# Two mixture-of-experts layers behind a channel attention: weights of three experts loaded earlier, smaller last groups, a table on partitions, and a one-hot table laid out by columns

### Which function is being tuned?

```python
qn = q / (norm(q, axis=1) + 1e-06); kn = k / (norm(k, axis=1) + 1e-06)   # over the tokens
s = kn.transpose(0, 2, 1) @ qn / tau                                     # 256 x 256 per batch
x = (v @ softmax(s)).reshape(10112, 256)

# first layer: one expert per token
logits = x @ w_gate; e_idx = argmax(logits, axis=1)
gate_w = softmax(logits)[arange(N), e_idx]; eom = sigmoid(x @ w_output_gate)
out[mask] = gate_w[mask, None] * eom[mask, e, None] * (relu(x[mask] @ w1[e]) @ w2[e])

# second layer: (token, expert) pairs in falling order of logit
for idx in argsort(-(x @ w_gate).flatten()):
    tok, e = idx // E, idx % E
    if assigned[tok] >= 0 or counts[e] >= N // E: continue
    assigned[tok] = e; counts[e] += 1
out[mask] = relu(x[mask] @ w1[e]) @ w2[e]                                # D 256, F 1024
```

### Which lines change?

Four things change together. (1) The weights of experts 0, 1 and 2 are loaded between the batches, each after one of the chunks that stand within the first batch's softmax, expert 3 after tile 2, and their preparation begins in the last steps of that softmax. (2) The last seven tiles make a group of 4 and one of 3, where they were one group of 7. (3) The table of the 86 tiles is computed with one tile per partition, and turned or spread by three small TensorE operations, where every partition computed all 86 tiles before. (4) `to_slot` is laid out so that the 128 one-hot values of a tile are adjacent, with the compared number stored twice, side by side; the matmul reads a tile's column of weights from adjacent elements.

```diff
-NG = -(-NT // G)
+GROUP_AT = [*range(0, NT - 7, G), NT - 7, NT - 3, NT]
+NG = len(GROUP_AT) - 1
...
-    due = {1: 0, 2: 1, 8: 2, 14: 3, 24: 4, 35: 5, 39: 6, 53: 7}
+    due = {2: 3, 22: 4, 38: 5, 42: 6, 53: 7}
     prep = Pieces([(k, int(n)) for k, n in (s.split() for s in (
-        "scale 0", "scale 1", "scale 2", "split 0", "scale 3", "split 1", "scale 4", "split 2",
-        "split 3", "scale 5", "split 4", "scale 6", "split 5", "scale 7", "split 6", "split 7"))])
-    gates = {36 + 2 * n: n for n in range(EX)}
+        "scale 0", "scale 1", "split 0", "scale 2", "split 1", "scale 3", "split 2", "scale 4", "split 3",
+        "split 4", "scale 5", "scale 6", "split 5", "scale 7", "split 6", "split 7"))])
+    gates = {34 + 2 * n: n for n in range(EX)}
...
-        if j % G == 3 and j > G or j == NT:
-            order.append(("place", (j - 4) // G, 0))
-        if j == 33:
+            if g and jj == (3 if GROUP_AT[g + 1] - GROUP_AT[g] == G else 2):
+                order.append(("place", g - 1, 0))
+        elif j == NT:
+            order.append(("place", NG - 1, 0))
+        if j == 32:
...
-        for _ in range(0 if j < 4 or quiet else 1 if j < 33 else 1 + j % 2):
+        for _ in range(0 if quiet else 1 if j < 33 else 1 + j % 2):
             order.extend(prep.step())
...
         if s % 3 == 0:
             chunk(n)
             n += 1
+            weights(s // 3)
+        elif s > 6:
+            for _ in range(2):
+                order.extend(prep.step())
...
-        e.tensor_tensor(out=ge, in0=idx.unsqueeze(2).to_broadcast([P, NTS, SEG]),
-                        in1=seg_end[:, :].unsqueeze(1).to_broadcast([P, NTS, SEG]), op=ALU.is_ge).then_inc(
-                            s_dve, own.up())
+        e.tensor_scalar(seg_in, seg_end[:, :], part, None, ALU.is_lt).then_inc(s_dve, own.up())
...
-        e.tensor_reduce(out=row_f, in_=gc, axis=AX.X, op=ALU.add).then_inc(s_dve, own.up())
+        e.tensor_reduce(out=row_t, in_=seg_v, axis=AX.X, op=ALU.add).then_inc(s_dve, own.up())
...
+        e.transpose(bank[5][0:1, P:P + NTS], row_t[0:NTS, :], ident[0:NTS, 0:NTS]).then_inc(s_tile_ps, 1)
...
+        e.transpose(bank[4][0:1, P:P + NTS], wexp_t[0:NTS, :], ident[0:NTS, 0:NTS]).then_inc(s_tile_ps, 1)
...
+        e.matmul(bank[7][:, 128:128 + 2 * NTS], ones_f[:, :], inv_d.rearrange("p m i -> p (m i)"), start=True,
+                 stop=True).then_inc(s_tile_ps, 1)
...
-    to_slot = [r.take(P * n, F16).rearrange("p (s j) -> p s j", j=n)
+    to_slot = [r.take(n * P, F16).rearrange("p (j h two) -> p j h two", h=P // 2, two=2)
...
-                m = e.matmul(rb[:, B_LIST + b * 2 * TE:B_LIST + (b + 1) * 2 * TE], to_slot[i // HOT][:, :, i % HOT],
+                m = e.matmul(rb[:, B_LIST + b * 2 * TE:B_LIST + (b + 1) * 2 * TE],
+                             to_slot[i // HOT][:, i % HOT].rearrange("p h two -> p (h two)"),
                              valued[:, :, :, i].rearrange("p v t -> p (v t)"), start=(i == lo), stop=(i == hi - 1))
...
-            e.tensor_copy(part_f, slot_p).then_inc(s_dve, own.up())
+            e.tensor_copy(part_f, slot_p.unsqueeze(2).to_broadcast([P, NTS, 2])).then_inc(s_dve, own.up())
...
-            e.tensor_tensor(out=to_slot[b], in0=iota_s[:, :, 0:n],
-                            in1=part_f[:, b * HOT:b * HOT + n].unsqueeze(1).to_broadcast([P, P, n]),
+            e.tensor_tensor(out=to_slot[b],
+                            in0=iota_s.rearrange("p (h two) -> p h two", two=2).unsqueeze(1).to_broadcast(
+                                [P, n, P // 2, 2]),
+                            in1=part_f[:, b * HOT:b * HOT + n, :].unsqueeze(2).to_broadcast([P, n, P // 2, 2]),
                             op=ALU.is_equal).then_inc(s_hots, 1)
```

More of the change, by code:

```diff
@@ L51 @@
 XG = 3
-NG = -(-NT // G)
+GROUP_AT = [*range(0, NT - 7, G), NT - 7, NT - 3, NT]
+NG = len(GROUP_AT) - 1
+GROUP_OF = [g for g in range(NG) for _ in range(GROUP_AT[g], GROUP_AT[g + 1])]
 PLACE5 = EX - 3
@@ L135, in chunk, with weights @@
             order.append(("load", n + RING, 0))
+    def weights(n):
+        order.append(("w", n, 0))
+        prep.ready.add(n)
     def tile(j, quiet=False):
@@ L139, in tile @@
             order.append(("x", j, 0))
[L140 to L143, removed]
-        if j % G == 3 and j > G or j == NT:
-            order.append(("place", (j - 4) // G, 0))
-        if j == 33:
+            g, jj = GROUP_OF[j], j - GROUP_AT[GROUP_OF[j]]
+            if j == GROUP_AT[g + 1] - 1:
+                order.append(("route", g, 0))
+                if g + 2 < NG:
+                    order.append(("v", g + 2, 0))
+            if g and jj == (3 if GROUP_AT[g + 1] - GROUP_AT[g] == G else 2):
[3 more added lines that the diff above has]
+        if j == 32:
             order.extend(("gload", n, 0) for n in range(2))
@@ L157, in tile @@
         if j in due:
-            order.append(("w", due[j], 0))
-            prep.ready.add(due[j])
-        for _ in range(0 if j < 4 or quiet else 1 if j < 33 else 1 + j % 2):
+            weights(due[j])
+        for _ in range(0 if quiet else 1 if j < 33 else 1 + j % 2):
             order.extend(prep.step())
@@ L460, in program @@
     wexp_i = sb("wexp_i", [1, NTS], I32)
-    tile_inv = sb("tile_inv", [P, NTS])
-    tile_ginv = sb("tile_ginv", [P, NTS])
+    tile_invs = sb("tile_invs", [P, 2 * NTS])
+    tile_inv, tile_ginv = tile_invs[:, 0:NTS], tile_invs[:, NTS:2 * NTS]
+    tile_row0 = sb("tile_row0", [P, 1])
     ids = sb("ids", [P, NTS])
     r = Room(arena, VT0, AWORDS - TW)
-    ge, gc = (r.take(NTS * SEG).rearrange("p (i s) -> p i s", s=SEG) for _ in range(2))
-    row_f, exp_f, idx = r.take(NTS), r.take(NTS), r.take(NTS)
+    seg_in, seg_v = r.take(SEG), r.take(SEG)
+    of_e, inv_e = r.take(EX), r.take(2 * EX).rearrange("p (m e) -> p m e", m=2)
+    row_t, exp_t, wexp_t, inv_t = r.take(1), r.take(1), r.take(1), r.take(2)
+    inv_d = r.take(2 * NTS).rearrange("p (m i) -> p m i", m=2)
     L = arena[:, AWORDS - TW:AWORDS].rearrange("p (i e) -> p i e", e=EX)
@@ L500, in program @@
     slot_i, slot_t, slot_p = (r.take(NTS).bitcast(I32) for _ in range(3))
-    tile_f, part_f, index_i = r.take(NTS, F16), r.take(NTS, F16), r.take(NTS, F16)
+    tile_f, index_i = r.take(NTS, F16), r.take(NTS, F16)
+    part_f = r.take(2 * NTS, F16).rearrange("p (j two) -> p j two", two=2)
     pref_b = r.take(EX, BF16)
@@ L522, in program @@
     above_r = above.rearrange("p (i m) -> p i m", m=CAND)
-    iota_s = attn[:, 0:P * HOT // 2].bitcast(F16).rearrange("p (s j) -> p s j", j=HOT)
+    iota_s = attn[:, 0:P // 2].bitcast(F16)
     iota_t = Room(arena, VT0 - NTS * TE // 2, VT0).take(NTS * TE, F16).rearrange("p (t i) -> p t i", t=TE)
@@ L577, in program @@
     s_count_ps, s_tail, s_table = sem("s_count_ps"), sem("s_tail"), sem("s_table")
+    s_tile, s_tile_ps = sem("s_tile"), sem("s_tile_ps")
     s_xscaled, s_xT, s_xhigh, s_xlow, s_hid, s_hhigh, s_hlow, s_y, s_square2, s_yscale, s_x2split, s_row2, s_x2, s_L = (
@@ L607, in program @@
     order = first_stage()
-    group_n = lambda g: min(G, NT - g * G)
+    group_n = lambda g: GROUP_AT[g + 1] - GROUP_AT[g]
     xr_before = lambda g: 16 * sum(group_n(h) for h in range(g) if h % XG == g % XG)
@@ L687, in sync_program @@
                 if n >= 2:
-                    e.wait_ge(s_x_ps, (n - 1) * G)
+                    e.wait_ge(s_x_ps, GROUP_AT[n - 1])
                 e.dma_start(v_buf[n % 2].rearrange("p (k t) -> p k t", k=KC)[:, :, 0:m],
-                            vT.rearrange("(k p) t -> p k t", p=P)[:, :, n * G * P:n * G * P + m]).then_inc(
+                            vT.rearrange("(k p) t -> p k t", p=P)[:, :, GROUP_AT[n] * P:GROUP_AT[n] * P + m]).then_inc(
                                 t_v[n % 2], 16)
@@ L828, in tensor_program @@
                 j = n
-                xb, vb, jj = x_bank[j % 3], v_buf[(j // G) % 2], j % G
+                g = GROUP_OF[j]
+                xb, vb, jj = x_bank[j % 3], v_buf[g % 2], j - GROUP_AT[g]
                 if jj == 0:
-                    e.wait_ge(t_v[(j // G) % 2], 16 * (j // G // 2 + 1))
+                    e.wait_ge(t_v[g % 2], 16 * (g // 2 + 1))
                 if j >= 3:
@@ L869, in tensor_program @@
                  start=True, stop=True).then_inc(s_count_ps, 1)
+        e.wait_ge(s_tile, 1)
+        e.transpose(bank[5][0:1, P:P + NTS], row_t[0:NTS, :], ident[0:NTS, 0:NTS]).then_inc(s_tile_ps, 1)
+        e.wait_ge(s_tile, 2)
+        e.transpose(bank[4][0:1, P:P + NTS], wexp_t[0:NTS, :], ident[0:NTS, 0:NTS]).then_inc(s_tile_ps, 1)
+        e.wait_ge(s_tile, 3)
+        e.matmul(bank[7][:, 128:128 + 2 * NTS], ones_f[:, :], inv_d.rearrange("p m i -> p (m i)"), start=True,
+                 stop=True).then_inc(s_tile_ps, 1)
         w_at = {}
@@ L1111, in scalar_program @@
             elif kind == "x":
-                j, g = n, n // G
-                jj = j % G
+                j, g = n, GROUP_OF[n]
+                jj = j - GROUP_AT[g]
                 e.wait_ge(s_x_ps, j + 1)
```

(37 more changed lines are left out.)

### What does the profiler show before the change?

One profiled execution on the slowest core, in us unless ns is written; L12 is line 12 of the kernel. 1 busy time (PEld: TensorE's weight loads), 2 busy tenths in 40 slices (PEclk: granted clock), 3 DMA queues, 4 the chain that ended last, 5 costly groups with the idle time before them and its releaser, 6 DMA issues.

```text
span 1436.8 us, 29392 instructions
## 1 busy us (share of the span) xinstructions
PE 1241.1 (86%) x10357; PEld 1001.9 (70%) x10357; DVE 877.0 (61%) x2569; ACT 585.8 (41%) x1275; POOL 363.2 (25%) x370
## 2 busy tenths in 40 slices
PE   7789697269999999999999537878999999989997
PEld 6677585158888888888887324565758576768776
DVE  3535446846666666566645687868687878772222
ACT  4457458225555555555333102223333333323342
POOL 3305425611111111111111003131414141423331
PEclk9898898779999999999999757979999999998999
DMA  8676874324555555555211011212121212231110
GB/s 289 238 289 252 284 279 173 111 85 148 181 198 183 189 183 189 177 184 184 76 35 35 16 59 41 81 41 81 49 85 52 81 56 78 59 145 44 41 52 22
DMA packets 59705, 181.19 MB, mean 126 GB/s; under 512 B 8656, under 2 KB 22864, under 8 KB 56496
## 3 DMA queue, kind: packets, MB, share of 16 engines
q1 hardware_dynamic: 41328, 136.72, 27.7%
q0 software_dynamic: 11472, 31.24, 6.7%
q10 hardware_dynamic: 6768, 11.36, 2.1%
HBM read 128.38 MB, written 50.91 MB: 125 GB/s over the span
## 4 chain that ended last, share of the span: by engine, by line
PE 57%; DVE 15%; issue 3%; ACT 3%; DMA 1%; POOL 1%; POOLq 0%; ACTq 0%; SPq 0%; DVEq 0%
PE bank L925 15%; PE bank L901 14%; PE bank L986 12%; PE bank L968 9%; PE bank L1000 3%; DVE W L1821 2%; DVE arena L1796 2%; DVE arena L1619 2%; PE bank L888 1%; PE bank L1010 1%; PE bank L953 1%; DMA W<-rows_mixed,row_of 1%; ACT arena L1062 1%; ACT arena L1184 1%; ACT W L1236 1%
## 5 line engine op out<-in xcount | busy, mean ns | idle before, releaser
L901 PE MATMUL bank<-arena,W 128*128 128x256 f16 (+1 forms) x2256 | 243.0, 265 | 3.5 <-DVE arena L1542 3.5
L925 PE MATMUL bank<-W,arena 128*128 x2064 | 239.7, 276 | 0.0
L986 PE MATMUL bank<-W 128*128 128x256 f16 (+1 forms) x1920 | 234.2, 280 | 2.5 <-DVE W L1821 2.5
L901 PEld LDWEIGHTS bank<-arena,W 128*128 x2256 | 209.0, 99 | 30.4 <-issue 4.7
L968 PE MATMUL bank<-W 128*128 128x512 f16 (+1 forms) x1152 | 222.7, 346 | 1.7 <-DVE W L1821 1.2
L925 PEld LDWEIGHTS bank<-W,arena 128*128 128x128 f16 x2064 | 201.3, 98 | 29.9
L986 PEld LDWEIGHTS bank<-W 128*128 128x128 f16 (+1 forms) x1920 | 188.3, 104 | 25.3 <-DVE W L1821 2.7
L1577 DVE SCALAR_TENSOR_TENSOR arena<-bank,arena 128x512 f16<-128x512 f32 (+1 forms) x188 | 113.9, 639 | 129.9 <-ACT arena L1168 129.8
L1821 DVE SCALAR_TENSOR_TENSOR W<-bank,W 128x512 f16<-128x512 f32 (+1 forms) x192 | 110.7, 592 | 115.3 <-ACT W L1236 114.7
L2005 POOL DMA_INDIRECT out<-arena,W x80 | 83.5, 1044 | 324.7 <-ACT arena L1245 306.4
L968 PEld LDWEIGHTS bank<-W 128*128 128x128 f16 x1152 | 108.2, 99 | 81.6 <-issue 6.3
(11 more groups left out here) (281 smaller groups left out, 1563.7 us busy)
## 6 DMA issues: line engine op xcount, KB each, us to landing
arena<-w SPq DMA_DIRECT2D x64, 512.0 KB, 4.0
w_halves<-arena SPq DMA_DIRECT2D x32, 512.0 KB, 3.4
W<-w_halves SPq DMA_DIRECT2D x8, 2048.0 KB, 8.8
W<-w SPq DMA_DIRECT2D x6, 2048.0 KB, 14.1
arena<-rows_by_expert SPq DMA_DIRECT2D x39, 258.0 KB, 4.1
rows_mixed<-arena ACTq DMA_DIRECT2D x39, 258.0 KB, 3.2
arena<-vT SPq DMA_DIRECT2D x9, 1024.0 KB, 8.2
W<-q SPq DMA_DIRECT2D x14, 640.0 KB, 4.9
```

The lines of the kernel that those rows point to most:

```text
L901: m = e.matmul(bank[c // 2][:, (c % 2) * 2 * P:(c % 2) * 2 * P + n], expert_w(i, wl * KC * FF + k_ * FF + c * P, P), x16[:, (xl * KC + k_) ...
L925: m = e.matmul(y_bank(i, t)[:, 0:CE], h[:, a:a + P], expert_w(i, W2H + (2 * c + wl) * CE, CE), start=(c == 0 and wl == 0 and hl == 0), sto ...
L986: m = e.matmul(yb[0:rows, 0:C], h2[:, a:a + rows], wb[:, 2 * HW + (2 * c + wl) * C:2 * HW + (2 * c + wl + 1) * C], start=(c == 0 and hl == ...
```

### What were the times without the change?

| what | before |
|---|---|
| time, median of 3 runs | 1438.43 us (1434.4 to 1438.97) |
| time of the profiled execution | 1438.48 us |
| its span | 1436.8 us |
| TensorE matmuls busy | 1241.1 us (86%) |
| VectorE busy | 877.0 us (61%) |
| ScalarE busy | 585.8 us (41%) |
| GpSimd busy | 363.2 us (25%) |
| chain that ended last: TensorE, VectorE, issue, ScalarE | 57%, 15%, 3%, 3% |
| on that chain: the list matmuls (L1000) | 3% |
| on that chain: filling the one-hot table (L1796) | 2% |

### Faster or slower?

Faster: a run takes 1.0% less time than it did.

| | before | after |
|---|---|---|
| time, median | 1438.7 us (1434.4 to 1441.26, 4 runs) | 1423.09 us (1421.61 to 1424.69, 4 runs) |
| ratio after / before | | 0.9898, 95% interval 0.9882 to 0.9913 |
| time of the profiled execution | 1438.48 us | 1421.61 us |
| its span | 1436.8 us | 1419.9 us |
| from its start to the first counting matmul of the third stage | 811.96 us | 808.72 us |

The kernel became 1.0% faster. Of the 16.9 us between the two spans, 13.7 us lie in the third stage and 3.2 us ahead of it; the median time fell by 15.6 us.

What follows compares the result with a forecast made beforehand. The prediction took TensorE to bound the kernel where the change matters most, busy 318.02 of 340 us from 960 to 1300 us. Lists 17, table 3, small groups 1 and weights 3 sum to 24 us: 1414 us, range 1400 to 1430.

Steps and rivals of the forecast that it cites:

- the lists: Third stage, TensorE: 688 list matmuls with weights laid out by columns give back 23 us, of which 17 us counted.
- the table: End of first stage: wide table operations beside GpSimd's last fifteen scatters go, 22.4 us against 19.1 us undisturbed; 3 us.
- the small groups: End of first stage: the last full group is placed one tile earlier; 1 us.
- the weights: 230 to 262 us, ScalarE preparing weights while tiles wait: about eight preparation steps move to the front; 3 us.
- the yardstick for one matmul: Third stage, TensorE: a list matmul falls from 64 ns to about 30 ns, the cost of a counting matmul with adjacent weights.
- The share that reaches the end: Third stage: three quarters of TensorE's 23 us shorten the kernel, as VectorE's routing chain keeps its length; 17 us.
- The way to a slower kernel: VectorE's one-hot table comparisons, 1218 ns, fall to half rate, adding some 50 us; kernel about 1446 us; chance of slower 0.07.

### Why was the prediction right in its direction and summed too much?

The forecast was 1414 us with a range of 1400 to 1430 us; 1423.09 us lies in it, 9 us above the forecast. It summed 17 us from the lists, 3 us from the table, 1 us from the small groups and 3 us from the weights, 24 us in all; 15.6 us came. The range was wide enough to hold what these terms had wrong: a list matmul was priced too cheap after the change, and the weights and the small groups gave nothing that shows.

**The main cause, shown.** The kernel is faster because TensorE reads the weights of the 688 list matmuls from adjacent elements instead of elements 32 bytes apart (12 bytes in the last 6 of a list's 86 tiles). With that layout alone in the kernel before, the time was 1425.44 us against 1437.54 us (ratio 0.9921, 0.9895 to 0.9946); with all the other parts and the old layout it was 1433.23 us against 1434.63 us (0.999, 0.9973 to 1.0007), so the 7 us counted for those parts are ruled out (they lie between 3.9 us faster and 1.0 us slower). In the profiles a run of 32 such matmuls fell from 2.17 to 1.42 us, the sum of their busy time from 45.6 to 31.1 us, and the third stage from 624.8 to 611.2 us.

**The step that failed for the lists: the yardstick for one matmul.** The prediction took the counting matmul beside it (it counts tokens for the routing), whose weights are adjacent, and priced a list matmul with adjacent weights at the same 30 ns, from 64 ns. It became 40 ns: a run of 32 takes 1.42 us, a single small matmul 0.18 us, and (1.42 - 0.18) / 31 = 40 ns. So TensorE got 14.5 us back and not 23. The counting matmul was no fair measure, because the other operand differs: it passes 64 adjacent columns, while a list matmul passes 20 values that stand 172 bytes apart. With those 20 laid out side by side as well, in an otherwise unchanged copy of the changed kernel, a list matmul took 25 ns and the kernel 1412.26 us (0.9805, 0.9754 to 0.9856, against the kernel before). With only the values laid out so, and the weights still 32 bytes apart, a run of 32 took 2.15 us and the time did not move (1.0014, 0.9993 to 1.0036). So the two reads overlap and the slower one shows: 64 ns for the strided weights, 40 ns for the strided values, 25 ns with neither. The change took away the slower one, and the next one came to light.

The kernel before holds a third stride. The last part of its one-hot table is six tiles wide and not sixteen, so the weights of these tiles stand 12 bytes apart. In its trace, list matmuls with weights 32 bytes apart start 62 to 63 ns after one another (the 64 ns above are the same spacing, read from the length of a run), and the last six start 47 ns after one another in the middle, 45 to 52 ns in all eight lists; with the values side by side it is 47 ns as well. After the change, with the weights adjacent and the values 172 bytes apart, all of them start every 39 to 40 ns. The last run of a list, 16 tiles and then these six, shows it too: 22 matmuls at 64 ns would take 0.18 + 21 x 0.064 = 1.52 us, and it takes 1.46 us:

```profile
1280.19 1.46 PE L1000 MATMUL bank<-arena 128*128 128x20 f16 x22 [0.58 <-DVE arena L1796]
```

The Trainium skill bears on this: SBUF — State Buffer, in its section on the DMA port swizzle, says that SBUF is read in lines of 16 bytes and that each access that goes to a new line pays; TensorE: Matmul & The Clock Gate, in the section on fast weight load, says that 128 weights that are not float32 are read as four chunks of 32 columns. An estimate from both pages: 20 values in 40 ns are 2.0 ns for each new line, and 32 columns of a chunk at 2.0 ns are 64 ns, which is what the strided weights took. By the same estimate 32 columns 12 bytes apart span 384 bytes, 24 lines, and should take 48 ns; the trace has 47 ns. The runs agree in these three numbers; that they come about in this way is not shown by any run.

**The share that reaches the end: probably too careful.** Three quarters of TensorE's saving were counted, because VectorE's routing chain keeps its length. In the profiles before and after, 13.7 of 14.5 us arrived. But the third stage takes 622.2 to 624.8 us in the four profiles with the lists as before, and 611.2 and 611.7 us in the two where the weights alone are adjacent: between 10.5 and 13.7 us arrive, 72% to 94%. With the values by tile as well, one profile has 10.0 of another 10.0 us. From 960 to 1300 us TensorE is busy 318 of 340 us before and after, so it goes on to bound the stretch. For the lists 17 us were forecast; their layout alone gave 11.4 us by its ratio (7.8 to 15.1).

**The table: right in the piece it named, not shown in the time.** Three microseconds were forecast from the end of the wide table operations that ran beside GpSimd's last fifteen scatters. These take 18.85 to 19.06 us in the four profiles with the new table and 21.31 to 22.41 us in the four with the old one. From the first of them to the first matmul of the first layer it is 29.32 to 30.34 us with the new table and 31.55 to 33.05 us with the old one, so about 2.5 us reach the next stage. The time of the kernel with the new table alone, 0.9977 (0.9952 to 1.0002), is consistent with that and doesn't show it by itself.

**The weights: wrong. The small groups: no gain to be seen.** The prediction counted 3 us for preparation steps moved from the end to the front, and 1 us for placing the last full group of eight tiles (group 8) one tile earlier. With the weights moved alone the time was 1439.99 us against 1437.54 us (1.0009, 0.9984 to 1.0033). What the prediction left out is where the remaining steps now stand: VectorE takes its work in the order of its program, and in the new order most of the splitting of the last expert's weights comes ahead of the slot numbers (the rows to scatter to) of group 7, the group before. The timeline of the kernel before, from the matmul on TensorE that ranks group 7's tokens to the group's first scatter on GpSimd:

```profile
247.42 0.20 PE L865 MATMUL bank<-hot,before_b 128*128 128x64 bf16 x1
...
248.66 0.22 DVE L1359 TENSOR_TENSOR arena<-bank,reg 128x64 f32<-128x64 f32 x1
...
250.31 1.17 POOL L1937 DMA_INDIRECT rows_by_expert<-arena,slot  x1 [7.66 <-DVE slot L1366]
```

and the same of the changed kernel:

```profile
246.83 0.20 PE L886 MATMUL bank<-hot,before_b 128*128 128x64 bf16 x1
...
248.86 3.86 DVE L1319 SCALAR_TENSOR_TENSOR W<-arena,wscale,W 128x1024 f16<-128x1024 f32 x3 [1.16 <-ACT W L1073]
...
252.64 0.22 DVE L1391 TENSOR_TENSOR arena<-bank,reg 128x64 f32<-128x64 f32 x1
...
254.28 1.18 POOL L1973 DMA_INDIRECT rows_by_expert<-arena,slot  x1 [6.27 <-DVE slot L1398]
```

The ranks are there 0.6 us earlier, but VectorE turns to them 5.8 us later (252.64 - 246.83), 1.2 us before the change. Group 7 starts at 253.21 to 257.58 us in the four profiles with moved weights and at 249.70 to 253.07 us in the four without, 4.5 us later on average. GpSimd then runs without the 4.4 to 4.9 us of pause that stood before group 8, so group 8 starts no earlier: 266.0 us on average with, 266.2 us without. Its slot numbers, ready at 261.14 us in the changed kernel, wait until 264.67 us for GpSimd's queue; the earlier placement of that group is lost in this wait, so its 1 us did not come here. What the small groups are worth without the moved weights was not tried.

**The way to a slower kernel did not come.** The prediction feared that the comparisons that fill the one-hot table fall to half their rate under the new operands; they keep 1218 ns for 2048 elements, so nothing was added to VectorE.

### What carries over to other kernels?

Where many small matmuls bound TensorE, look at the strides of both operands: here the slower read set the spacing, and curing one showed the other, so a neighbour is a fair yardstick only if both its operands read alike. Storing a broadcast number twice, side by side, let both tables be laid out for TensorE at no cost on VectorE (1218 ns for the table before and after; 599, 599 and 439 ns for the values); the same layouts with the number stored once were not tried. When work is moved earlier in an in-order queue, ask which small step that others wait for it now stands in front of.

### What did the runs show of the hardware that was not expected?

The values' stride mattered at all: 20 columns are less than a third of the counting matmul's 64, and yet cost more, 40 ns against 30 ns, while they stood 172 bytes apart, and 25 ns side by side.

What stretched a scatter's issue on GpSimd was the kind of operation beside it, not its length. The timeline of the kernel before:

```profile
275.59 1.68 DVE L1438 TENSOR_TENSOR arena<-arena,seg_end 128x1462 f32<-128x1462 f32 x1
275.65 2.46 POOL L1937 DMA_INDIRECT rows_by_expert<-arena,slot  x1 [0.30 <-issue]
...
281.11 1.66 DVE L1452 TENSOR_TENSOR arena<-arena,seg_e 128x1462 f32<-128x1462 f32 x1
281.62 2.00 POOL L1937 DMA_INDIRECT rows_by_expert<-arena,slot  x1 [0.30 <-issue]
282.80 1.68 DVE L1455 TENSOR_REDUCE arena<-arena 128x86 f32<-128x1462 f32 x1
283.93 0.97 POOL L1937 DMA_INDIRECT rows_by_expert<-arena,slot  x1 [0.30 <-issue]
```

Beside a product or comparison of two SBUF operands an issue takes 2.46 and 2.00 us; beside a reduction of the same 1462 elements, which takes as long, it keeps its 0.97 us. The two long issues end 0.84 and 0.85 us after the end of the operation under which they began (277.27 and 282.77 us), and so do the other two of the last fifteen that begin under one: the issue seems to wait until that operation is done. The Trainium skill, SBUF — State Buffer, in its section on the two separate sides, says that an operation of VectorE with two SBUF inputs takes a port pair that GpSimd shares, against a GpSimd operation that reads SBUF, and that whichever starts first keeps it for the whole instruction. These rows agree; that the issue reads SBUF is not shown by any of them.

The start of the same scatter moves from run to run by about as much as the parts in question are worth: group 7 starts at 250.31, 249.70 and 251.53 us in three profiles whose first stage is the same program, and at 254.28 and 257.39 us in the changed kernel and its copy with the values by tile. Lengths between two events of one profile are therefore the safer reading; positions were compared as averages over four profiles.
